# Turning rows on VectorE through DRAM hops and 512 B strips, in place of TensorE transposes, in a fused attention and mixture-of-experts kernel

### What does this kernel compute?

```python
def _attn_ref(q, k, v):                      # (8, 8, 576, 64), chunks of 64 tokens
    scores = scale * np.matmul(q_c, k_c.transpose(0, 1, 2, 4, 3))
    attn = softmax(scores)                   # written out in the original
    return np.matmul(attn, v_c).reshape(B, H, S, D)

def _moe_ref(x, w_in, w_out, g_ln):          # x (4608, 512)
    h = x @ w_in                             # 1024 wide
    solu = h * softmax(h)
    return layernorm(solu, eps=1e-06) * g_ln @ w_out

def _moe2_ref(x, w_gate, w_output_gate, w1, w2):   # 8 experts, F = 1024
    e_idx = np.argmax(x @ w_gate, axis=1)
    gate_w = softmax(x @ w_gate)[np.arange(N), e_idx]
    eom = 1.0 / (1.0 + np.exp(-(x @ w_output_gate)))
    for e in range(E):
        mask = e_idx == e
        h = np.maximum(x[mask] @ w1[e], 0.0)
        out[mask] = gate_w[mask, None] * eom[mask, e, None] * (h @ w2[e])
    return out
```

### What does the change do?

From slot 2 on, the inner rows are not turned by TensorE, except in the last slot. VectorE transposes the ReLU's result within 32x32 blocks, half by half (`turn`), ScalarE asks for a DMA of each half (256 KB) to DRAM and, when that has landed, for one back that puts strips of 128 floats on their partitions (`spread_hidden`); ScalarE and VectorE split what comes back. From slot 4 on, GpSimd gathers each row as four strips of 512 B with four indirect DMAs in place of one, from records fetched in two layouts, and VectorE turns them (`turn_strips`) in place of TensorE. The rows of the weights are laid out on the host to fit. The transposes that remain on TensorE read or are written in the interleaved order.

```diff
+STRIPED = 4
...
+    hops = [nc.dram_tensor(f"hidden_hop{i}", (P, HALF), f32, kind="Internal").ap() for i in range(2)]
...
+        turned = [x[:, :] for x in (sb("turned0", [P, HALF], f32), sb("turned1", [P, HALF], f32))]
+        spread = [x[:, :] for x in (sb("spread0", [P, HALF], f32), sb("spread1", [P, HALF], f32))]
+        def grouped(x):
+            return x.rearrange("p (g k t) -> p g k t", g=4, k=4)
+        def by_group(x):
+            return x.rearrange("p k (g t) -> p g k t", g=4)
+        def strips(x):
+            return x.rearrange("p (k j f) -> p k j f", k=4, j=4)
+        def interleaved(x):
+            return x.rearrange("p (k f j) -> p k j f", k=4, j=4)
+        def on_array(s, last=False):
+            return last or isinstance(s, int) and s < TABLED
+        def moved(s):
+            return s - TABLED + 1
         xg = [prob[:, :, :].rearrange("p h t -> p (h t)"), xg1[:, :]]
+        strips_in = [sb(f"strip_rec{i}", [P, 4 * REC], i32) for i in range(4)]
+        strip_row = [sb(f"strip_row{i}", [P, 4], i32) for i in range(2)]
+        strip_no = sb("strip_no", [P, 1], i32)
+        id_x4 = sb("id_x4", [P, UN], i32)
+        xt = sb("xt", [P, DM], f32)
+        def striped(n):
+            return not (isinstance(n, int) and n < STRIPED)
+        def rounds(c, u, ring):
+            return (c - 1) * (4 // ring) + u // ring + 1
...
             def gathered(x):
-                transposed(S_ps, [x[:, kk * P:(kk + 1) * P] for kk in range(KD)], ident[:, :]).then_inc(tx_tp, 1)
+                blocks_x = x.rearrange("p (d k) -> p k d", k=KD)
+                transposed(S_ps, [blocks_x[:, kk, :] for kk in range(KD)], ident[:, :]).then_inc(tx_tp, 1)
...
-                if has(1) and not first_late:
+                if has(1) and not first_late and not striped(s + 1):
                     next_rows()
...
                 if final(has):
                     hidden_half(s, 1)
-                elif has(0):
+                elif has(0) and on_array(s):
                     hidden(s)
...
+                if striped(s):
+                    act.wait_ge(m1, s)
+                    act.wait_ge(xt_d, s - STRIPED + 1)
+                    copy(xh[:, :, :], quad(xt), tx_hi)
+                else:
+                    act.wait_ge(tx_tp, s + 1)
+                    copy(xh[:, :, :], quad(S_ps), tx_hi)
+            def relu(s, last=False):
                 act.wait_ge(m1, s + 1)
-                act.activation(hs[:, 0:HALF], H_ps[:, 0:HALF], ACT.Relu).then_inc(h0_ev, 1)
-            def hidden_low(s):
-                act.wait_ge(g0_tp, s + 1)
-                copy(dh[:, 0:4, :], quad(X_ps), g0_hi)
-            def hidden_up(s):
-                act.wait_ge(g1_tp, s + 1)
-                copy(dh[:, 4:8, :], quad(T1), g1_hi)
+                if on_array(s, last):
+                    if last:
+                        act.wait_ge(turned_d[0], moved(s) - 1)
+                    act.activation(interleaved(hs[:, 0:HALF]), strips(H_ps[:, 0:HALF]), ACT.Relu).then_inc(h0_ev, 1)
+                else:
+                    at_least(act, turned_d[0], moved(s) - 1)
+                    act.activation(hs[:, 0:HALF], H_ps[:, 0:HALF], ACT.Relu).then_inc(h0_ev, 1)
+            def hidden_low(s, last=False):
+                if on_array(s, last):
+                    act.wait_ge(g0_tp, TABLED + 1 if last else s + 1)
+                    copy(dh[:, 0:4, :], quad(X_ps), g0_hi)
+                else:
+                    act.wait_ge(spread_in[0], moved(s) * 16)
+                    copy(by_group(dh[:, 0:4, :]), grouped(spread[0]), g0_hi)
+            def hidden_up(s, last=False):
+                if on_array(s, last):
+                    act.wait_ge(g1_tp, TABLED + 1 if last else s + 1)
+                    copy(dh[:, 4:8, :], quad(T1), g1_hi)
+                else:
+                    act.wait_ge(spread_in[1], moved(s) * 16)
+                    copy(by_group(dh[:, 4:8, :]), grouped(spread[1]), g1_hi)
             def hidden(s):
                 at_least(act, mm2_done, NT + s)
                 hidden_low(s)
                 hidden_up(s)
+            def spread_hidden(s):
+                for h in range(2):
+                    wait_alone(act, spread_in[h], (moved(s) - 1) * 16, passed)
+                    wait_alone(act, turned_d[h], moved(s), passed)
+                    act.dma_start(hops[h], turned[h]).then_inc(hop_out[h], 16)
+                for h in range(2):
+                    wait_alone(act, hop_out[h], moved(s) * 16, passed)
+                    at_least(act, (g0_lo, g1_lo)[h], s)
+                    act.dma_start(spread[h].rearrange("p (g n) -> p g n", g=4),
+                                 hops[h].rearrange("(g f) (j n) -> (f j) g n", g=4, j=4)).then_inc(spread_in[h], 16)
...
                 if has(0):
                     hidden(s - 1)
-                    relu(s)
+                    relu(s, final(has))
                 else:
                     act.wait_ge(mm2_done, NT + s - 1)
-                    hidden_up(s - 1)
+                    hidden_up(s - 1, True)
                 if has(1):
                     rows(s + 1)
+                if has(0) and not final(has):
+                    spread_hidden(s)
                 mid, end = piece_bounds(act, s, has)
                 if has(0):
                     split_pieces(act, *mid, raw_in, 16, high)
                 if final(has):
                     act.wait_ge(y_half, 1)
-                    hidden_low(s)
+                    hidden_low(s, True)
...
+            def turn_strips(c, u):
+                n = c * 4 + u
+                dve.wait_ge(strips_got[u % 2], rounds(c, u, 2) * 64)
+                dve.wait_ge(tx_hi, n)
+                dve.wait_ge(tx_lo, n)
+                dve.transpose(xt[:, :].rearrange("p (k g t) -> p g k t", k=KD, g=4),
+                              xg[u % 2].rearrange("p (g f k) -> p g k f", g=4, k=KD)).then_inc(xt_d, 1)
+            def relu(s, last=False):
                 dve.wait_ge(m1, s + 1)
-                at_least(dve, g1_tp, s)
-                dve.tensor_scalar(hs[:, HALF:], H_ps[:, HALF:], 0.0, None, ALU.max).then_inc(h1_ev, 1)
-            def hidden_low(s):
+                if on_array(s, last):
+                    if not last:
+                        at_least(dve, g1_tp, s)
+                    else:
+                        dve.wait_ge(turned_d[1], moved(s) - 1)
+                    dve.tensor_scalar(interleaved(hs[:, HALF:]), strips(H_ps[:, HALF:]), 0.0, None, ALU.max).then_inc(h1_ev, 1)
+                else:
+                    dve.wait_ge(g1_tp, TABLED)
+                    at_least(dve, turned_d[1], moved(s) - 1)
+                    dve.tensor_scalar(hs[:, HALF:], H_ps[:, HALF:], 0.0, None, ALU.max).then_inc(h1_ev, 1)
+            def turn(s):
+                for h, ev in enumerate((h0_ev, h1_ev)):
+                    dve.wait_ge(ev, s + 1)
+                    at_least(dve, hop_out[h], (moved(s) - 1) * 16)
+                    dve.transpose(turned[h].rearrange("p (j k t) -> p k j t", j=4, k=4), strips(hs[:, h * HALF:(h + 1) * HALF])).then_inc(turned_d[h], 1)
...
                     hidden(s - 1)
-                    relu(s)
+                    if has(1) and striped(s + 1):
+                        turn_strips(c, u + 1)
+                    relu(s, final(has))
+                    if not final(has):
+                        turn(s)
                 else:
                     dve.wait_ge(mm2_done, NT + s - 1)
-                    hidden_up(s - 1)
+                    hidden_up(s - 1, True)
...
-                pool.dma_start(slot_rec[u % 4][:, :], table[bass.ds(base, P), :]).then_inc(rec_in[u % 4], 16)
+                rows = table[bass.ds(base, P), :]
+                if striped(c * 4 + u):
+                    if not (isinstance(c, int) and c <= 1) or isinstance(c, int) and c == 1 and u >= 4:
+                        wait_alone(pool, row_set, c * 4 + u - 4 - STRIPED + 1, passed)
+                    four = rows.rearrange("(t g) r -> t (g r)", g=4)
+                    pool.dma_start(strips_in[u % 4][:, :], four.unsqueeze(0).to_broadcast([4, P // 4, 4 * REC])).then_inc(strip_rec_in[u % 4], 16)
+                    pool.dma_start(slot_rec[u % 4][:, :], rows.rearrange("(t g) r -> g t r", g=4)).then_inc(rec_in[u % 4], 16)
+                else:
+                    pool.dma_start(slot_rec[u % 4][:, :], rows).then_inc(rec_in[u % 4], 16)
+            def gather_strips(c, u):
+                n, b = c * 4 + u, u % 2
+                wait_alone(pool, strip_rec_in[u % 4], rounds(c, u, 4) * 16, passed)
+                if not (isinstance(n, int) and n < STRIPED + 2):
+                    wait_alone(pool, strips_got[b], (rounds(c, u, 2) - 1) * 64, passed)
+                    wait_alone(pool, xt_d, n - 2 - STRIPED + 1, passed)
+                else:
+                    wait_alone(pool, tx_tp, n - 1, passed)
+                four = strips_in[u % 4][:, :].rearrange("p (g r) -> p g r", g=4)
```

(75 more changed lines are left out.)

### Where does the old version spend its time?

How to read it: one execution, slowest core, us unless ns; L and a number is a source line. 1 busy time by engine, 2 the same in 40 slices (tenths; PEclk the granted TensorE clock), 3 DMA queues, 4 the chain that set the end, 5 groups by cost and what they waited for, 6 DMA issues and landing times.

```text
span 1027.2 us, 24297 instructions
## 1 busy us (share of the span) xinstructions
PE 1010.6 (98%) x7343; PEld 839.0 (82%) x7344; DVE 551.4 (54%) x1143; ACT 396.3 (39%) x732; POOL 250.7 (24%) x457
## 2 busy tenths in 40 slices
PE   7999999999999999999999999999999999999997
PEld 5888888888888888888878888888888888888885
DVE  6886767677676767676547444233333432442521
ACT  6544443444443444434333334243343322432421
POOL 5681312112121212021323222212222222222211
PEclk9999999999999999999999999999999999999999
DMA  9352222222111222210014445233232431331110
GB/s 323 133 186 84 84 81 76 83 83 83 54 60 63 83 83 83 73 63 31 23 52 155 154 141 164 82 114 123 74 121 94 128 116 41 106 119 60 40 35 31
DMA packets 41602, 97.17 MB, mean 95 GB/s; under 512 B 8254, under 2 KB 8382, under 8 KB 41536
## 3 DMA queue, kind: packets, MB, share of 16 engines
q1 hardware_dynamic: 32000, 75.28, 22.1%
q0 software_dynamic: 9248, 20.70, 6.3%
q10 hardware_dynamic: 288, 0.27, 0.1%
HBM read 76.66 MB, written 20.60 MB: 95 GB/s over the span
## 4 chain that ended last, share of the span: by engine, by line
PE 94%; DMA 2%; issue 1%; DVE 1%; ACT 1%; SPq 0%; POOL 0%; POOLq 0%; ACTq 0%; DVEq 0%
PE H_ps L479 39%; PE Y_ps L479 39%; PE X L471 8%; PE S L471 3%; PE X L626 2%; PE S L610 2%; PE L_ps L597 1%; DMA stage<-in_moe_w_in 1%; PE L_ps L479 1%; DMA stage<-in_experts 0%; DMA xg<-x_rows,slot_rec 0%; POOL route_table L1463 0%; DMA route_table<-rec,posi 0%; DVE wx L1017 0%; ACT wx L803 0%
## 5 line engine op out<-in xcount | busy, mean ns | idle before, releaser
L479 PE MATMUL Y_ps<-wx,dh 128*128 128x512 f32 (+1 forms) x1184 | 375.9, 398 | 0.4 <-DVE dl L1017 0.4
L479 PE MATMUL H_ps<-wx,xh 128*128 (+1 forms) x960 | 262.8, 395 | 0.4 <-DVE xl L1017 0.2
L479 PEld LDWEIGHTS Y_ps<-wx,dh 128*128 128x128 f32 x1184 | 214.2, 188 | 41.1 <-DVE dl L1017 1.1
L479 PE MATMUL Y_ps<-wx,dl 128*128 128x512 f32 (+1 forms) x592 | 231.6, 391 | 0.0
L479 PEld LDWEIGHTS H_ps<-wx,xh 128*128 128x128 f32 x960 | 175.6, 188 | 34.6 <-issue 0.8
L479 PE MATMUL H_ps<-wx,xl 128*128 (+1 forms) x480 | 148.0, 390 | 0.0
L1017 DVE TENSOR_TENSOR dl<-X,dh 128x512 fp32r<-128x512 f32 x152 | 97.7, 684 | 90.4 <-ACT dh L785 89.9
L1017 DVE TENSOR_TENSOR wx<-stage,wx (+1 forms) x58 | 70.4, 1225 | 119.3 <-ACT wx L983 119.3
L479 PEld LDWEIGHTS Y_ps<-wx,dl 128*128 128x128 f32 x592 | 111.1, 188 | 24.6
L479 PEld LDWEIGHTS H_ps<-wx,xl 128*128 128x128 f32 x480 | 90.1, 188 | 19.1
L785 ACT ACTIVATE dh<-X 128x512 fp32r<-128x512 f32 x152 | 81.9, 592 | 10.5 <-PE X L471 6.1
(11 more groups left out here) (215 smaller groups left out, 1141.7 us busy)
## 6 DMA issues: line engine op xcount, KB each, us to landing
stage<-in_experts SPq DMA_DIRECT2D x64, 512.0 KB, 3.5
stage<-in_q SPq DMA_DIRECT2D x36, 256.0 KB, 3.8
stage<-in_v SPq DMA_DIRECT2D x36, 256.0 KB, 3.4
x_rows<-x SPq DMA_DIRECT2D x36, 256.0 KB, 2.5
stage<-in_k SPq DMA_DIRECT2D x35, 256.0 KB, 4.6
stage<-in_moe_w_out SPq DMA_DIRECT2D x4, 512.0 KB, 6.7
stage<-in_moe_w_in SPq DMA_DIRECT2D x3, 512.0 KB, 7.0
slot_rec<-route_table POOLq DMA_DIRECT2D x40, 2.0 KB, 2.5
```

Source lines behind the costliest of these rows:

```text
L479: i = pe.matmul(acc[:, c0:c0 + HALF], x[:, kk, :], w(part, kk * cols + c0), start=first and x is hi and part == 0, stop=last and x is lo)
```

### What were the times without the change?

| what | value |
| --- | --- |
| median of 3 runs | 1029.69 us (1028.4 to 1031.38) |
| span of the profiled execution | 1027.2 us |
| PE busy over the span | 1010.6 us (98%) |
| PE on the chain that ended last | 94% |
| DVE, ACT, POOL busy | 551.4, 396.3, 250.7 us |
| from 700 to 750 us: PE, DVE, ACT, POOL busy | 50.00, 18.03, 17.18, 10.35 us |
| from 700 to 750 us: granted clock, DMA share, GB/s | 1.00, 0.31, 102 |
| busiest fortieth of the span: DMA tenths, GB/s | 9, 323 |

### What did the forecast say?

TensorE was taken to bound the expert slots, losing 59 us of transposes; with 1.5 us of contention the slot became about 11.3 us for 12.24, saving 35 us, taken as 33: 997 us, range 973 to 1034.

### What happened to the run time?

Change in run time: +11.1%.

The changed kernel takes 1143.68 us (1142.24 to 1145.86) against 1029.32 us of the kernel before: a ratio of 1.1115, 95% interval 1.1095 to 1.1135. It is 114 us slower.

The account below looks back on a forecast made before the run.

Parts of the forecast that it names:

- TensorE bounds the kernel before and loses some 59 us of transposes: Expert slots: TensorE always busy; eight transposes leave about 37 slots (1.02 us each), four leave about 36 (0.58 us).
- pieces of 512 B on the DMA engines: DMA load: hops add 1 MB a slot to 1.25 MB, from 102 to some 200 GB/s, meeting weight bursts.
- the hops' loop: VectorE's ReLU, turns, write, read, copies, next strips' turn: about 9.7 us undisturbed, where TensorE leaves 10.7.
- turn of the next strips: VectorE, before the next ReLU can start: estimated 0.6 us, as the other 128x512 operations there.
- Contention on the DMA engines, named as the danger: Hops in 512 B pieces meet weight bursts; 1.5 us added to the loop, making the slot about 11.3 us.
- The way to the other side: Hops 2 us more each under load: loop about 13.7 us, kernel about 1082 us; chance of slower 0.19.
- the 1.5 us that had been added for contention: Allowance on the loop from ReLU to ReLU: 1.5 us, giving a slot of about 11.3 us instead of 12.24.

Follow-up runs that it names:

- strips alone: Full change without hops: gathered rows come as strips turned on VectorE, TensorE turns inner rows; 1104.05 us, ratio 1.073 to the kernel before.
- hops alone: Full change without strips: inner rows go through the DRAM hops, gathered rows fetched and turned as before; 1062.47 us, ratio 1.0326 to the kernel before.
- the route without DRAM: Against the kernel with only the hops: each half moved SBUF to SBUF by four transfers, asked for by ScalarE; 1096.96 us, ratio 1.0666 to the kernel before.

### Why was the prediction wrong?

The prediction was 997 us, faster by 33, with a range of 973 to 1034; the kernel took 1143.68 us, slower by 114.

The main cause of the outcome is two loops between engines that the change closes, both longer than the slot of 12.24 us. The first is GpSimd's: it asks for the strips' record, waits for it to land, makes row numbers, sends four gathers 1.3 us apart, sends the scatter of Y, and waits until that has landed before it asks for the next record. That is 15.4 us in a round of the kernel with the strips alone, and the mean slot was 15.25 us with the full change after the other loop had been shortened; the kernel then still took 1143.02 us. With the two records asked for at other times, so that GpSimd waited for no landing, strips alone went from 1104.05 to 1016.12 us. The second is the hops': with GpSimd's loop out of the way the change still took 1112.22 us.

**That TensorE bounds the kernel before and loses some 59 us of transposes** was right in kind. The size was too large: four transposes less brought 0.44 us a slot (12.24 to 11.80), where their weight loads span 0.58, and with eight less the undisturbed slots are 11.3 to 11.5 us, about 0.8 us less, where 1.02 us had been counted. All twelve would be worth about 1.3 us a slot, 48 us in 37, by an estimate from these slots.

**GpSimd's own round, which the prediction left out of its sum,** is the step that failed first. It named the fetching of strips only as pieces of 512 B on the DMA engines. It never added up GpSimd's program order. In the kernel before it reads (start us, length us, instruction, idle before):

```profile
709.26 1.02 POOL L1514 DMA_INDIRECT out<-x,slot_rec  x1 [2.26 <-ACT x L947]
714.47 0.57 POOL L1498 DMA_DIRECT2D slot_rec<-route_table  x1 [4.20 <-issue]
718.16 0.99 POOL L1504 DMA_INDIRECT xg<-x_rows,slot_rec  x1 [3.11 <-issue]
721.50 1.02 POOL L1514 DMA_INDIRECT out<-x,slot_rec  x1 [2.34 <-ACT x L947]
```

Without the 2.34 us for Y this round is 9.9 us: 5.2 from the scatter to the next record, 3.7 to the gather, 1.0 for the gather. In a round of 12.24 us both waits for a landing were hidden. With strips alone the same three parts were 5.3, 4.5 and 5.6 us: the four gathers put 4.6 us more between the records and the scatter, the second record and the row numbers most of the rest, and the two waits came into the open. The strips alone made the kernel take 1104.05 us, 76 more than before.

**That the hops' loop (from one ReLU on VectorE to the next) takes 9.7 us, 11.2 with contention,** was wrong too. In one slot of the changed kernel it was 16.8 us, read from its trace:

| part of the loop | counted, us | in the slot at 751 us |
| --- | --- | --- |
| ReLU and two turns | 1.9 | 2.0 |
| write, to its landing | 2.5 | 5.4 |
| from there to the high copy | 3.4 | 5.4 |
| high and low copies | 1.3 | 3.1 |
| turn of the next strips | 0.6 | 1.0 |

In the third part the read itself landed in 2.8 us. The sum left out what ScalarE does between the read and the high copy in program order: the register reads of the pieces' bounds and their branches (2.4 us here), two weight pieces and a scaling. It counted one high and one low copy, where each half has one of either. With hops alone, doing the register reads before the waits, and nothing else, took the kernel from 1062.47 to 1025.46 us; there, most of what TensorE had waited for were weights that ScalarE split late (15.9 us, to 5.0 us for the inner rows). The prediction had seen that ScalarE waits ahead of the weight pieces, but gave that no time of its own. The turn of the strips took 1.09 us, not 0.6, and it stands ahead of VectorE's ReLU, in the loop. With GpSimd waiting for no landing, these register reads done first gave 43 us (1112.22 to 1069.34), and turning the strips after the inner rows, with the writes asked for ahead of the next rows' copy, another 41 us (to 1027.89); these last two were moved together, and their shares were not told apart.

**Contention on the DMA engines, named as the danger,** did not decide it. The way to the other side that the prediction gave was hops of 2 us more each under load. In the changed kernel the median landings were 2.4 and 3.2 us; the second half's write took 3.7 us in the mean (5.1 to 5.6 us in 11 of 37 slots), 1.2 us over the 2.5 assumed and within the 1.5 us that had been added for contention. With SyncE asking for the hops that mean was 2.5 us and the kernel took 1154.5 us, so the loss stands without these late writes; what makes them late is not shown. Load does lengthen the reads where slots are short, to 3.9 us with hops alone and the register reads first, and to 4.9 us with both parts in the best order, but those kernels took 1025.46 and 1027.89 us with a DMA share of 0.57 and 0.61 from 660 to 1000 us, where the changed kernel's was 0.49: more load, shorter loops, less time.

**The clock fell as well, which was not foreseen.** TensorE's granted clock, 1.00 before, is 0.89 to 0.93 in the stretches of 50 us from 650 to 1100 us. TensorE idled, for instance, for 3.9 us before its Y at 749.72; the granted clock then reads 0.50 from 751 to 753 us, the lower of its two levels, 1.2 in place of 2.4 GHz, and 1.00 from 754 on. From the first to the last of the 24 matmuls of a Y it took 6.9 us after such a wait and 5.3 us before the change. The section on the HAM clock gate in the Trainium skill's page "TensorE: Matmul & The Clock Gate" states these two levels and that idleness brings on the lower; the trace agrees. The fall is a consequence of the loops: with GpSimd freed and strips alone the clock is 0.998. What it costs beside them no run shows.

On the landings, the Trainium skill's page "DMA: Bandwidth & Descriptors", section "Anatomy of one DMA — SWDGE (gpsimd) path", gives about 2.0 us of fixed cost for a transfer, most of it the receipt of the write. It is stated there for GpSimd's path. This case's trace agrees in kind: GpSimd's records of 8 KB take 2.1 us to land in the median with strips alone and 2.3 us in the changed kernel.

What stays open: why the change in its best order (GpSimd waiting for no landing, register reads and writes first, strips turned last) stops at 1027.89 us and a mean slot of 11.91 us, when all transposes are gone. It gains 0.33 us in each of 35 slots, 11.6 us, and loses nearly as much before them: the fourth scaling in the slots comes at 596.38 us in place of 585.37. Its trace still has TensorE waiting 11.5 us for weights' low parts and 9.0 us for the inner rows', and its reads land in 4.9 us; none of this was taken away by a run. A hop order that leaves ScalarE's waits out altogether without sharing the weights' queue was not tried.

### What carries over to other kernels?

Taking work off the busiest engine pays only if each new round, from an engine's instruction back to the same one in the next slot, is shorter than the slot. Add it up for every engine that issues transfers, GpSimd first, with each landing it waits for, and with all that stands behind a wait in program order, register reads and branches too. Ask early for what is needed late: with the strips alone, two records asked for a slot earlier and a slot later were worth 88 us, and with the hops alone a few register reads moved ahead of a wait 37 us, with not one instruction taken out. And look at a landing's spread, not only its median: the writes landed in 2.4 us in the median, and yet the second half's took over 5 us in 11 of 37 slots.

### What did the runs show of the hardware?

- With hops alone, a write of 256 KB to DRAM lands in 2.2 us in the median when ScalarE asks for it, and in 3.8 us when SyncE does, whose queue carries the weights; with the full change it lands in 2.1 us when SyncE asks. So the shared queue alone does not explain the 3.8 us.
- Eight issues of 64 KB transfers from SBUF to SBUF take ScalarE 5.2 us, 0.65 us each, and land in 3.4 us, where a 256 KB read from DRAM lands in 4.4 us with hops alone. The kernel with the route without DRAM was the slower one, by 34 us.
- A transpose of 128x512 by VectorE takes 0.69 us from rows of adjacent elements and 1.09 us where it reads every fourth element; the ReLU takes ScalarE 0.60 us with a plain output and 1.09 us with an output of every fourth element.
- A wait that the profile puts down to a transfer of weights was not that transfer's: moving register reads shortened the stretch after the reads' issue from 2.49 to 0.64 us.
